# Reordering a kernel's opening: table load, clears, ready signal and first loads

### Which function is being tuned?

```python
k_n = k / (norm(k) + 1e-6)
for t in range(S):
    y[t]  = q[t] @ state
    v_old = state @ k_n[t]
    state = state + beta[t] * outer(k_n[t], v[t] - v_old)
x  = y as (3072, 384)
xn = x / rms(x) * rms_g
x  = (silu(xn @ w_gate) * (xn @ w_val)) @ w_out          # d_ff 1536
h  = x @ w_in                                            # d_ff 2048
out = (h * tanh(softplus(h))) @ w_out2
```

### Which lines change?

The activation table is loaded in front of ScalarE's waits. Ahead of the ready signal VectorE clears only `q_raw` and sets the two rows of powers; the padding of `kn`, `kc_hi` and `kc_lo` (now only their padding columns) and the state buffers are cleared after it, under a new semaphore `s_pads`. The waits for constants move from the front of the slots into `settle`, which POOL and ACT call between slots -4 and -3 and DVE calls inside unit 0's `inv` step; TensorE (PE) waits for everything before its slots, as before. The level operands of levels 2 and 3 are filled in ACT's `settle`, and those of levels 4 to 7 become four steps at the front of slot -3's set-up list, so that this list has 13 steps and not 9. The queue issues the queries of unit 0 ahead of the keys of unit 1. POOL's low half of unit 0's queries waits for unit 0's normalised keys `kn`.

```diff
+        SET_UP[-3] = [("diagonal", level) for level in range(4, LEVELS + 1)] + SET_UP[-3]
...
+                if c == 1 - AHEAD:
+                    settle()
                 if c == UNITS:
                     first_x()
...
# SP
-            load_k(Unit(1))
             sp.wait_ge(s_ready, 1)
             load_q(Unit(0))
+            load_k(Unit(1))
             load_w(0)
...
# POOL
                 elif step == "kn":
+                    if u.c == 0:
+                        pool.wait_ge(s_prep, prep_n(u, "kn"))
                     pool.wait_ge(s_qhi, u.count(1, 1))
...
+            def settle():
+                pool.wait_ge(s_const, 48)
+                pool.wait_ge(s_causal, 1)
+
             pool.wait_ge(s_ready, 1)
-            pool.wait_ge(s_const, 48)
-            pool.wait_ge(s_causal, 1)
...
# ACT
-            act.wait_ge(s_const, 48)
-            act.wait_ge(s_ready, 1)
-            nc.scalar.preload_act_table_set("silu_and_others")
-            for level in range(2, LEVELS + 1):
+            def diagonal(level, _=None):
                 eye, dst = ident16, Pm[:, level - 2, :, :]
                 if level <= MASKED:
                     eye, dst = columns(eye, level, 1), columns(dst, level, 1)
                 nc.scalar.copy(dst, eye.unsqueeze(1).to_broadcast(list(dst.shape))).then_inc(s_eye, 1)
-            act.wait_ge(s_causal, 1)
+
+            def settle():
+                act.wait_ge(s_const, 48)
+                for level in (2, 3):
+                    diagonal(level)
+                act.wait_ge(s_causal, 1)
+
+            nc.scalar.preload_act_table_set("silu_and_others")
+            act.wait_ge(s_ready, 1)
...
# DVE
                 if step == "inv":
+                    if u.c == 0:
+                        settle()
                     dve.wait_ge(s_len, u.count(1, 1))
...
-            for x in (kc_hi[:, :, :, :], kc_lo[:, :, :, :], kn[:, :, :], q_raw[:, :, :, :], St[:, :, :], S_hi[:, :, :], S_lo[:, :, :]):
-                nc.vector.memset(x, 0.0).then_inc(s_zero, 1)
+            def settle():
+                dve.wait_ge(s_const, 48)
+                (causal, masks, g_col as before) ... .then_inc(s_causal, 1)
+                dve.wait_ge(s_causal, 1)
+
+            nc.vector.memset(q_raw[:, :, :, :], 0.0).then_inc(s_zero, 1)
             nc.vector.memset(powers[:, 0, :], 0.5).then_inc(s_zero, 1)
             nc.vector.memset(powers[:, 1, :], -0.5).then_inc(s_zero, 1)
-            dve.wait_ge(s_zero, 9)
+            dve.wait_ge(s_zero, 3)
             nc.vector.memset(small_m[:, :], 0.0).then_inc(s_ready, 1)
+            pads = (kn[:, :, D:DP], kc_hi[:, :, :, D:DP], kc_lo[:, :, :, D:DP], St[:, :, :], S_hi[:, :, :], S_lo[:, :, :])
+            for x in pads:
+                nc.vector.memset(x, 0.0).then_inc(s_pads, 1)
             dve.wait_ge(s_ready, 1)
+            dve.wait_ge(s_pads, len(pads))
...
# PE
             pe.wait_ge(s_ready, 1)
+            pe.wait_ge(s_pads, 6)
             pe.wait_ge(s_const, 48)
+            pe.wait_ge(s_causal, 1)
```

More of the change, by code:

```diff
@@ L282, in build @@
         s_zero = sem("s_zero")
+        s_pads = sem("s_pads")
         s_carry = sem("s_carry")
@@ L467, in w2_chunk_split, with phase1_slots @@
             return w2_split(n, (W2_SPLIT if n < KT else W2O_SPLIT) - 1)
-        def phase1_slots(body, lead, first_x):
+        def phase1_slots(body, lead, settle, first_x):
             for c in range(-AHEAD, UNITS + 1):
+                if c == 1 - AHEAD:
+                    settle()
                 if c == UNITS:
@@ L663, in nothing @@
                 pass
+            def settle():
+                pool.wait_ge(s_const, 48)
+                pool.wait_ge(s_causal, 1)
             pool.wait_ge(s_ready, 1)
-            pool.wait_ge(s_const, 48)
-            pool.wait_ge(s_causal, 1)
             phase1_slots({"prep": prep, "inv": inv, "chain": nothing, "norm": norm, "xT": xT, "mlp": nothing, "x2": nothing,
-                          "weights": nothing, "weights2": nothing}, POOL_LEAD, lambda: None)
+                          "diagonal": nothing, "weights": nothing, "weights2": nothing}, POOL_LEAD, settle, lambda: None)
         @block.scalar
@@ L828, in _ @@
                 nc.scalar.copy(dst, eye.unsqueeze(1).to_broadcast(list(dst.shape))).then_inc(s_eye, 1)
-            act.wait_ge(s_causal, 1)
+            def settle():
[5 more added lines that the diff above has]
+            act.wait_ge(s_ready, 1)
             phase1_slots({"prep": prep, "inv": inv, "chain": chain, "norm": norm, "xT": xT, "mlp": mlp, "x2": x2_out,
-                               "weights": weights, "weights2": weights2}, ACT_LEAD, first_x)
+                               "diagonal": diagonal, "weights": weights, "weights2": weights2}, ACT_LEAD, settle, first_x)
             nc.scalar.preload_act_table_set("mish")
@@ L1022, in weights2 @@
                 nc.vector.tensor_tensor(lo, src, hi.bitcast(F32), ALU.subtract).then_inc(s_w2lo, 1)
-            for x in (kc_hi[:, :, :, :], kc_lo[:, :, :, :], kn[:, :, :], q_raw[:, :, :, :], St[:, :, :], S_hi[:, :, :], S_lo[:, :, :]):
-                nc.vector.memset(x, 0.0).then_inc(s_zero, 1)
+            def settle():
+                dve.wait_ge(s_const, 48)
+                nc.vector.tensor_scalar(causal[:, 0, :], upper, -N_SCALE / K_SCALE ** 2, None, ALU.mult)
+                nc.vector.tensor_scalar(causal[:, 1, :], upper, N_SCALE / K_SCALE ** 2, None, ALU.mult)
+                masks = const16[:, 1:1 + LEVELS, :]
+                nc.vector.tensor_scalar(masks, masks, 1.0 / N_SCALE, None, ALU.mult)
+                nc.vector.tensor_scalar(g_col[:, :], g_col[:, :], W_SCALE, None, ALU.mult).then_inc(s_causal, 1)
+                dve.wait_ge(s_causal, 1)
@@ L1031, in _ @@
             dve.wait_ge(s_ready, 1)
[L1032 to L1037, removed]
@@ L1038, in _ @@
-            dve.wait_ge(s_causal, 1)
+            dve.wait_ge(s_pads, len(pads))
             phase1_slots({"prep": prep, "inv": inv, "chain": chain, "norm": norm, "xT": xT, "mlp": mlp, "x2": x2_out,
-                               "weights": weights, "weights2": weights2}, DVE_LEAD, first_x)
+                               "diagonal": x2_out, "weights": weights, "weights2": weights2}, DVE_LEAD, lambda: None, first_x)
             def low_part(x):
@@ L1258, in _ @@
             pe.wait_ge(s_ready, 1)
+            pe.wait_ge(s_pads, 6)
             pe.wait_ge(s_const, 48)
+            pe.wait_ge(s_causal, 1)
             phase1_slots({"prep": prep, "inv": inv, "chain": chain, "norm": norm, "xT": xT, "mlp": mlp, "x2": x2_out,
-                              "weights": weights, "weights2": weights2}, 0.0, lambda: None)
+                              "diagonal": x2_out, "weights": weights, "weights2": weights2}, 0.0, lambda: None, lambda: None)
             def hidden(x):
```

### What did one profiled run look like?

One profiled execution on the slowest core, in us unless ns is written; L12 is line 12 of the kernel. 1 busy time (PEld: TensorE's weight loads), 2 busy tenths in 40 slices (PEclk: granted clock), 3 DMA queues, 4 the chain that ended last, 5 costly groups with the idle time before them and its releaser, 6 DMA issues.

```text
span 1177.8 us, 36404 instructions
## 1 busy us (share of the span) xinstructions
PE 1112.7 (94%) x15969; PEld 1000.8 (85%) x15969; DVE 621.0 (53%) x1045; ACT 631.1 (54%) x1217; POOL 459.4 (39%) x316
## 2 busy tenths in 40 slices
PE   2567999999999999999999999999999999999998
PEld 1245899999999999999999999988888888888886
DVE  5888677777776677777766763443121212212111
ACT  4456666676677777777776665453332323232222
POOL 2657666666666666666666650000000000000000
PEclk9978999999999999999999999999999999999999
DMA  4321011111111111111111000430100000010000
GB/s 132 95 70 53 16 30 30 30 30 30 30 30 37 36 34 37 31 30 30 30 30 30 16 16 9 176 115 1 54 1 27 27 27 27 1 55 1 27 1 27
DMA packets 40332, 44.47 MB, mean 38 GB/s; under 512 B 6000, under 2 KB 34288, under 8 KB 39792
## 3 DMA queue, kind: packets, MB, share of 16 engines
q1 hardware_dynamic: 40176, 42.15, 11.9%
HBM read 32.70 MB, written 9.44 MB: 36 GB/s over the span
## 4 chain that ended last, share of the span: by engine, by line
PE 89%; DVE 4%; POOL 2%; ACT 2%; issue 2%; DMA 1%; SPq 0%; ACTq 0%; DVEq 0%; POOLq 0%
PE bank L1234 24%; PE bank L1272 17%; PE bank L1287 17%; PE bank L1247 12%; PE bank L1111 3%; PE bank L1134 3%; PE bank L1150 2%; PE bank L1148 2%; PE bank L1175 1%; PE bank L1198 1%; PE bank L1194 1%; PE bank L1205 1%; POOL Noff L633 1%; PE bank L1091 1%; PE bank L1157 1%
## 5 line engine op out<-in xcount | busy, mean ns | idle before, releaser
L633 POOL TENSOR_TENSOR Noff<-NA_hi,const 128x512 f16<-128x512 f16 (+1 forms) x144 | 267.8, 1874 | 234.0 <-ACT NA_hi L686 233.0
L1047 DVE TENSOR_TENSOR g_lo<-gg,g_hi 128x512 fp32r<-128x512 f32 x96 | 66.5, 693 | 281.2 <-ACT gg L843 281.0
L840 ACT ACTIVATE g_hi<-bank 128x512 fp32r<-128x512 f32 x96 | 57.4, 598 | 258.3 <-PE bank L1272 258.3
L1234 PE MATMUL bank<-xT_hi,wg_hi 128*128 128x128 f16 x864 | 159.7, 220 | 0.7 <-DVE xT_lo L978 0.7
L1234 PE MATMUL bank<-xT_hi,wv_hi 128*128 128x128 f16 x864 | 156.8, 219 | 3.4 <-DVE hid_lo L995 3.4
L1247 PE MATMUL bank<-hid_hi,wo_hi 128*128 128x128 f16 x864 | 158.4, 219 | 1.2 <-DVE hid_lo L995 1.2
L1234 PE MATMUL bank<-xT_lo,wg_hi 128*128 128x128 f16 x864 | 159.6, 220 | 0.0
L1234 PE MATMUL bank<-xT_hi,wg_lo 128*128 128x128 f16 x864 | 159.5, 220 | 0.0
L1247 PE MATMUL bank<-hid_lo,wo_hi 128*128 128x128 f16 x864 | 158.1, 219 | 0.0
L1247 PE MATMUL bank<-hid_hi,wo_lo 128*128 128x128 f16 x864 | 158.0, 219 | 0.0
L1234 PE MATMUL bank<-xT_lo,wv_hi 128*128 128x128 f16 x864 | 156.5, 219 | 0.0
(11 more groups left out here) (151 smaller groups left out, 3172.5 us busy)
## 6 DMA issues: line engine op xcount, KB each, us to landing
stage<-w_out SPq DMA_DIRECT2D x7, 768.0 KB, 4.8
k_raw<-k_tok SPq DMA_DIRECT2D x24, 192.0 KB, 2.4
q_raw<-q_col SPq DMA_DIRECT2D x48, 96.0 KB, 2.5
v_raw<-v_tok SPq DMA_DIRECT2D x24, 192.0 KB, 2.9
x_col<-x2T SPq DMA_DIRECT2D x24, 192.0 KB, 2.1
xt_lo<-x_col SPq DMA_DIRECT2D x6, 768.0 KB, 5.0
out_col<-ot SPq DMA_DIRECT2D x6, 768.0 KB, 3.5
stage<-w_in SPq DMA_DIRECT2D x3, 1024.0 KB, 5.5
```

The source lines that it names most:

```text
L633: nc.gpsimd.tensor_tensor(Noff[:, u.par, level % 2, hs, :], NA_hi[:, u.tri, hs, 0, :], mask, ALU.mult).then_inc(s_pm, 1)
L840: nc.scalar.activation(g_hi[:, x.f % 4, :], HB[x.f % 4][:, :], ACT.Mish).then_inc(s_ghi, 1)
L1047: nc.vector.tensor_tensor(g_lo[:, x.f % 4, :], gg[:, x.f % 2, :], g_hi[:, x.f % 4, :].bitcast(F32), ALU.subtract).then_inc(s_glo, 1)
L1234: mm = nc.tensor.matmul(out[:, m * P:(m + 1) * P], w[:, k, f * P:(f + 1) * P], x[:, u.par, k, :], start=(k == 0 and i == 0), stop=(k == KT ...
```

### How long did it take before?

| what | value |
|---|---|
| time, median of 3 | 1179.05 us |
| the profiled execution's own time | 1179.68 us |
| its span | 1177.8 us |
| granted TensorE clock, mean | 0.986 |
| busy: PE, DVE, ACT, POOL | 94%, 53%, 54%, 39% |
| busy from 0 to 10 us: PE, DVE, ACT, POOL | 0.00, 4.35, 4.72, 0.20 us |
| busy from 16 to 40 us: PE, DVE, ACT, POOL | 11.14, 17.32, 10.91, 13.71 us |
| keys `k_raw`: issue to landing, median | 2.4 us |
| weights `stage`: issue to landing, median | 4.8 us |

### Did it help?

The kernel now needs 0.62% less time.

The changed kernel took 1172.01 us, the median of 6 runs (1170.25 to 1172.53), against 1179.1 us before (6 runs, 1178.65 to 1179.25). The ratio is 0.9938, with a 95% interval of 0.9926 to 0.9951: about 7 us faster. Its profiled execution took 1172.04 us, with a span of 1170.2 us.

A forecast was written before the change was run, and what follows sets the result against it. TensorE, busy from about 130 us, was taken to follow an opening paced by other engines. From 1179.05 us, minus 6.6 (squares), minus 0.9 (small step), plus 0.5 (slot -3) gave 1171.05, taken as 1171.2; range 1168.5 to 1175.0 us.

The forecast's parts named there:

- The opening is held by ScalarE, and a microsecond taken there reaches the end: Opening: ScalarE holds the chain until unit 0's keys are squared at 10.53 us; time taken there should reach the end.
- The condition on the ready signal: Opening: the early start of the squares, near 3.9 us, needs the ready signal early as well.
- The squares start near 3.9 us, 6.6 us earlier: Opening, ScalarE: table loaded in front, fills behind and ready signal early let unit 0's key squares start 6.6 us earlier.
- Some 0.9 us more goes, since the queries' low half comes later than VectorE's small step: Opening: VectorE's 1.11 us step on eight elements no longer runs beside GpSimd's low half of the queries, saving 0.9 us.
- Slot -3 gives 0.5 us back: Slot -3: four fills enter ScalarE's list and nine weight steps are squeezed into the last two thirds, losing 0.5 us.
- The sum, 1171.2 us: Whole kernel: 1179.05 - 6.6 - 0.9 + 0.5 = 1171.05, taken as 1171.2 us.
- The strongest other side: Slot -3's second half: four weight steps at 2.6 us give back 10 us, ending near 1182; chance of slower 0.04.

### Why was the prediction right, and where its parts were not?

The main cause of the 7 us is ScalarE's order at the opening. Before, it squared unit 0's keys only after the last constant had landed (5.27 us), a table load of 1.28 us and six fills of 4.07 us; after, it squares them at 3.32 us, as soon as they are there. With ScalarE's old order put back alone, and all the rest of the change kept, the kernel took 1177.23 us against 1178.12 us before, a ratio of 0.9996 (0.9986 to 1.0005): the gain was gone. The end follows the squares. With the squares at 10.91, 9.44, 6.76, 5.12 and 3.32 us (old order; fills in front; table behind the constants; late ready signal; the whole change) the ratios to the kernel before, each taken on the same chip, were 0.9996, 0.9987, 0.9974, 0.9958 and 0.9938. From first to last the squares moved 7.6 us and the ratio 0.0058 of 1179 us, 6.8 us. Neighbours in this series are not all told apart by their intervals; its ends are.

Point by point:

- *The opening is held by ScalarE, and a microsecond taken there reaches the end.* Right, with about 0.9 us for each on average, by that series. The condition on the ready signal was right too: with the ready signal left late, at 5.02 us, the squares waited for it until 5.12 and the kernel took 1173.12 us, ratio 0.9958. So ScalarE's new order without the early signal gives some 5 us (0.0042 of 1179), and the early signal the last 2 or so, an estimate, since the two intervals (0.9944 to 0.9973 and 0.9926 to 0.9951) overlap a little; the early signal without ScalarE's new order gives nothing that can be measured.
- *The squares start near 3.9 us, 6.6 us earlier.* They started at 3.32, 7.2 us earlier: the second key load, issued at 1.19 us, released them 2.1 us later, where the estimate took the median of 2.4 us of all key loads of the kernel, and added some.
- *Some 0.9 us more goes, since the queries' low half comes later than VectorE's small step.* The size was right: from squares to transpose it took 4.27 us in place of 5.13, and the small step 0.17 in place of 1.11. That the low half comes later was right too. Which line of the change does it was left open. It is not the wait that the diff adds on GpSimd: without that wait the step stayed at 0.17 us and the ratio at 0.9941. The queries, loaded late against the keys, reach GpSimd only at 8.3 us, when the keys are done.
- *Slot -3 gives 0.5 us back.* The mechanism was right and the net size off: 0.1 us. The lead over the kernel before was 8.08 us at unit 0's normalised keys, 8.97 at the first Gram matmul and 7.94 at unit 1's keys, so clearing the front won 0.9 us and crowding cost 1.0 us behind it. The crowding is the weight steps, not the fills: with slot -3's four fills taken out of the list and its places left empty, the pair of masks still took 3.80 us; with the weight steps spread over the whole slot again it took 3.24 us, as before the change. VectorE's weight halves and GpSimd's masks lie beside each other there and lengthen each other. The Trainium skill, page "SBUF — State Buffer", section "SBUF: two separate sides", says that a VectorE instruction with two SBUF inputs and a GpSimd instruction that reads SBUF share one pair of ports, and that whoever starts first keeps it for the whole instruction. The trace agrees that they get in each other's way, with 3.80 against 3.24 us here; that the first to start goes through does not follow from the recorded starts, as the pairs of rows in the last section show.
- *What the sum left out* is a further loss of 0.95 us between units 2 and 3 in the profiled execution, by the same kind of meeting. From unit 2's keys to unit 3's that execution took 31.40 us; the other seven kernels of this case, the one before among them, took 30.36 to 30.45 us. So this is the outcome of one meeting and not a cost of the change. Whether it falls so in every execution of the changed kernel is open, since one was traced; its six times, five from 1171.89 us up and one of 1170.25, would fit a meeting that can go either way.
- *The sum, 1171.2 us against 1172.0 measured.* That they lie so close is in part luck: the opening gave 8.1 us up to unit 0's keys where 7.5 were forecast, slot -3 took 0.1 and not 0.5, and the 0.95 us that was left out cancelled both.
- *The strongest other side: four weight steps at 2.6 us each on the chain, 10 us back.* It did not happen, and the reverse was nearer: their later places spared the opening a wait. With the weight steps at their old places the first one waited on ScalarE for its weights until 10.94 us, the low half of the keys stood behind it on VectorE, the Gram matmuls started 2.6 us later, and unit 1's keys still came 2.5 us later. That kernel took 1172.66 us, ratio 0.9953, on a chip where the changed kernel without GpSimd's idle wait took 1170.56; the intervals of the two ratios overlap, so that this reaches the end is shown by the trace more than by the times.

On the table: its load takes 1283 ns before and after the change. The Trainium skill, page "ScalarE: Activation LUTs", section "What ACT_TABLE_LOAD costs", gives the same 1283 ns and adds a drain of about 1380 ns for every switch of sets. The traces show the load and no drain beside it: in the kernel before, the fills started at 6.56 us, where the first load, from 5.27, ends. The same holds for the later switch to a second set: that load ran from 775.28 to 776.56 us, and ScalarE was at work until 775.26 and again from 776.57. Putting the table back behind the constants, in front of the fills, moved the squares by 1.47 us, of which 0.18 us was the constants' later landing in that run.

### What carries over to other kernels?

At the opening of a program, look for the first instruction of the long chain and ask what stands in front of it on its own engine that it does not need: a table load that could precede every wait, fills that end at 10.6 us and are first read at 33.7, a wait for constants that only others use. Move them only together with the next limit behind them, here the ready signal, since the gain is the smaller of the two. When a step that needs a load moves earlier with everything else, check that its load has landed: an engine that issues in order will hold the chain for it.

### What did the runs show of the hardware that was not expected?

**One meeting of VectorE and GpSimd, decided either way.** In all eight traces the same two instructions start 60 ns apart, GpSimd's first, and it is not always the same one that waits. Timeline of the kernel before:

```profile
81.05 1.76 POOL L633 TENSOR_TENSOR Noff<-NA_hi,const 128x512 f16<-128x512 f16 x1 [6.51 <-ACT NA_hi L686]
...
81.11 0.68 DVE L1004 SCALAR_TENSOR_TENSOR wo_lo<-stage,wo_hi 128x512 f16<-128x512 f32 x1
```

Of the changed kernel:

```profile
73.22 1.16 POOL L639 TENSOR_TENSOR Noff<-NA_hi,const 128x512 f16<-128x512 f16 x1 [6.51 <-ACT NA_hi L694]
...
73.28 1.64 DVE L1020 SCALAR_TENSOR_TENSOR wo_lo<-stage,wo_hi 128x512 f16<-128x512 f32 x1
```

VectorE's 0.68 us became 1.64, GpSimd's 1.76 became 1.16, and since VectorE was on the chain there, this is the 0.95 us lost between units 2 and 3. In the other six kernels the same pair took 1.75 and 0.68 us, as before the change: there GpSimd, though recorded as the first to start, is the one that runs long. What decides it is not shown.

**The granted clock of the opening.** From 16 to 40 us the granted clock was 1.00 (2.4 GHz) in the profile before the change and 0.57 in the mean after it: 1.00 up to 18 us, 0.50 (1.2 GHz) from 18 to 38. Yet TensorE was no faster before. The matmuls on 512 columns with which the kernel keeps TensorE warm took 0.61 to 0.63 us there from 16.5 to 44.6 us, at a reading of 1.00, and 0.38 us from 45.3, at 1.00 as well. After the change they took 0.61 to 0.63 us up to 13.8, at 1.00, then 0.38 at 16.85, 0.61 to 0.63 from 20.5 to 37.6, at 0.50, and 0.38 from 40.7 to 44.4, at 1.00. So it is in all eight traces: the reading is 1.00 from the start while these matmuls take 0.61 to 0.63 us, and once the first of them has taken 0.38 us the two go together, 0.38 us at 1.00 and 0.61 at 0.50, apart from single matmuls between at a change of level. In an opening such as this the matmuls tell TensorE's level and the reading does not.

Up to unit 1's keys the difference in the reading cost nothing: from unit 0's keys to unit 1's it took 26.63 us in the run with the table behind the constants, at 1.00, and 26.64 us in the run without GpSimd's added wait, at 0.57, with nearly all of these matmuls at 0.61 to 0.63 us in both. Later the level can matter. With ScalarE's old opening put back, they took 0.61 us or more from 41 to 55 us, where before the change they took 0.38 from 45.3 to 51.7; VectorE waited 0.32 and 0.94 us for Gram matmuls there, against none and 0.53 before, and half of that kernel's lead of 1.4 us at unit 1's keys went that way. This was read from two traces and not tested alone.
